# Scores of two groups at once, with the low part of k as row tiles, transposes in out's bank, and later w_out loads

## The diff under test

Scores: k_hi by q_mix first, then k_lo by the high part of q alone, as products of 64 rows, the two heads in the two halves of the array. From slot 40 (round 2) on, the scores of two groups are issued together, in both bank pairs. The transposes of tiles 1 to 8 go to out's bank, four chunks at a time, the second four after the first have been split; the output product waits for both. Half of tile 0's first output product moves from round 1 to round 2. The w_in load is issued one slot later and the w_out load two, and the slots of the w_out splits, and the chunks of each round, are dealt out anew.

```diff
-TURN = {1: (3, 1), 2: (4, 1), 6: (1, 1), 7: (1, 1)}
+TURN = {1: ((3, 1), (3, 1)), 2: ((4, 1), (6, 0)), 6: ((0, 1), (2, 0)), 7: ((0, 1), (2, 0))}
-OUT_0 = {1: {(8, 0): (0, 1, 2), (10, 0): (3, 4, 5), (11, 0): (6, 7)},
...
+OUT_0 = {1: {(10, 0): (0, 1), (11, 0): (2, 3)},
...
-OUT_TILE_0 = {(0, 0): (0, 1, 2, 3), (1, 0): (4, 5), (2, 0): (6, 7)}
+REST_0 = {(0, 0): (4, 5, 6), (1, 0): (7,)}
+REST_1 = {(2, 1): (0, 1, 2), (3, 0): (3, 4, 5, 6, 7)}
...
-WOUT_SLOT = [21, 25, 28, 29, 31, 33, 35, 36]
+WOUT_SLOT = [21, 25, 27, 31, 32, 35, 36, 38]
+DOUBLE = ROUND[2]
...
-            return s_ps[group % 2 if group < FIRST_BATCH else 0]
+            return s_ps[0 if FIRST_BATCH <= group < DOUBLE else group % 2]
...
-        def lnt_ps(t):
-            return h_ps if t == 0 else s_ps[1]
+        def lnt_ps(t, g):
+            if 0 < t < TAIL - 1:
+                return out_ps
+            return (h_ps if t == 0 else s_ps[1])[:, g, :]
...
-                if slot in WIN_SLOT[:-1]:
-                    load_win(WIN_SLOT.index(slot) + 1)
+                if slot - 1 in WIN_SLOT[:-1]:
+                    load_win(WIN_SLOT.index(slot - 1) + 1)
...
-                if slot in WOUT_SLOT[:-2]:
-                    load_wout(WOUT_SLOT.index(slot) + 2)
+                if slot - 2 in WOUT_SLOT[:-2]:
+                    load_wout(WOUT_SLOT.index(slot - 2) + 2)
...
-                keys = slice(g * QT, (g + 1) * QT)
-                for e in range(2):
-                    dst = score_bank(group)[0:QT, e, 0:S]
...
-                        q = q_mix[j][:, e, :]
-                        pe.matmul(dst, k_lo[j][:, e, keys], q, start=True, stop=False)
-                        last = pe.matmul(dst, k_hi[j][:, e, keys], q, start=False, stop=True)
-                last.then_inc(scores_done, 1)
+                parts = []
+                for i in range(group, group + count):
+                    keys = slice(i % NQ * QT, (i % NQ + 1) * QT)
+                    parts += [(keys, e, score_bank(i)[0:QT, e, 0:S], slice(e * D, (e + 1) * D)) for e in range(2)]
...
+                for keys, e, dst, own in parts:
+                    pe.matmul(dst, k_hi[j][:, e, keys], q_mix[j][:, e, :], start=True, stop=False)
+                for keys, e, dst, own in parts:
+                    last = pe.matmul(dst, k_lo[j][own, keys], q_mix[j][own, e, :], start=False, stop=True)
+                    if e == 1:
+                        last.then_inc(scores_done, 1)
...
-            def transpose_ln(t):
+            def transpose_ln(t, g):
                 pe.wait_ge(ln_ready, t + 1)
...
+                if 0 < t < TAIL - 1:
+                    if g == 0:
+                        pe.wait_ge(out_copied, 2 * t)
+                    else:
+                        pe.wait_ge(lnt_split, 2 * t + 1)
...
+                    if n == 0 and c == 0 and 0 < t < TAIL - 1:
+                        pe.wait_ge(lnt_split, 2 * t + 2)
+                    elif n == 0 and c % 4 == 0:
...
-                scores(slot)
+                if slot < DOUBLE:
+                    scores(slot, 1)
+                elif slot % 2 == 0:
+                    scores(slot, 2)
```

More of the change, by code:

```diff
@@ L42 @@
              26: [(4, 0)], 27: [(4, 1)], 28: [(5, 0), (5, 1)]}
-IN_0 = {1: {(0, 0): (0, 1), (2, 0): (2, 3), (3, 0): (4, 5)},
[3 rows of a table removed]
-TURN = {1: (3, 1), 2: (4, 1), 6: (1, 1), 7: (1, 1)}
-IN_1 = {1: {(4, 0): (0, 1), (6, 0): (2, 3), (7, 0): (4, 5)},
[3 rows of a table removed]
-OUT_0 = {1: {(8, 0): (0, 1, 2), (10, 0): (3, 4, 5), (11, 0): (6, 7)},
[3 rows of a table removed]
-OUT_1 = {1: {},
[3 rows of a table removed]
-OUT_TILE_0 = {(0, 0): (0, 1, 2, 3), (1, 0): (4, 5), (2, 0): (6, 7)}
+IN_0 = {1: {(0, 0): (0,), (2, 0): (1, 2), (3, 0): (3,), (4, 0): (4, 5)},
[3 rows of a table added]
+TURN = {1: ((3, 1), (3, 1)), 2: ((4, 1), (6, 0)), 6: ((0, 1), (2, 0)), 7: ((0, 1), (2, 0))}
+IN_1 = {1: {(6, 0): (0, 1), (7, 0): (2, 3), (8, 0): (4, 5)},
[3 rows of a table added]
+OUT_0 = {1: {(10, 0): (0, 1), (11, 0): (2, 3)},
[3 rows of a table added]
+OUT_1 = {1: {},
[3 rows of a table added]
+REST_0 = {(0, 0): (4, 5, 6), (1, 0): (7,)}
+REST_1 = {(2, 1): (0, 1, 2), (3, 0): (3, 4, 5, 6, 7)}
 def form(t):
@@ L70 @@
 H_SLOT = [max(IN_TILE_0)] + [ROUND[t] + max(IN_1[form(t)])[0] for t in range(1, TAIL)]
-TURN_SLOT = [ROUND[t] + TURN[form(t)][0] for t in range(1, TAIL)]
-OUT_0_SLOT = [ROUND[t] + max(OUT_0[form(t)])[0] for t in range(1, TAIL)]
-OUT_1_SLOT = [ROUND[2] + max(OUT_TILE_0)[0]] + [ROUND[t + 1] - 1 for t in range(2, TAIL)]
+TURN_SLOT = [[ROUND[t] + TURN[form(t)][g][0] for t in range(1, TAIL)] for g in range(2)]
+OUT_0_SLOT = [ROUND[2] + max(REST_0)[0]] + [ROUND[t] + max(OUT_0[form(t)])[0] for t in range(2, TAIL)]
+OUT_1_SLOT = [ROUND[2] + max(REST_1)[0]] + [ROUND[t + 1] - 1 for t in range(2, TAIL)]
 WIN_SLOT = [3, 7, 11, 15, 19, 23]
-WOUT_SLOT = [21, 25, 28, 29, 31, 33, 35, 36]
+WOUT_SLOT = [21, 25, 27, 31, 32, 35, 36, 38]
 FIRST_BATCH = NQ * PLAIN + NQ
+DOUBLE = ROUND[2]
 def split_slot(n):
@@ L107, in build @@
         k_hi = [sb(f"k_hi{j}", [128, 2, S], F32R) for j in range(2)]
-        k_lo = [sb(f"k_lo{j}", [128, 2, S], F32R) for j in range(2)]
+        k_lo = [sb(f"k_lo{j}", [128, S], F32R) for j in range(2)]
         v = [sb(f"v{j}", [QT, 2, NQ, D]) for j in range(2)]
@@ L222, in lnt_of @@
                 return tuple(w[g][:, :, :].rearrange("p e s -> p (e s)")[:, 0:4 * TT].rearrange("p (c n) -> p c n", n=TT)
-                             for w in (q_mix, k_lo))
+                             for w in (q_mix, k_hi))
             return tuple(w[:, 4 * g:4 * g + 4, :] for w in (lnt_hi, lnt_lo))
         def score_bank(group):
-            return s_ps[group % 2 if group < FIRST_BATCH else 0]
+            return s_ps[0 if FIRST_BATCH <= group < DOUBLE else group % 2]
         def h_of(t):
             return s_ps[1] if t == 1 else s_ps[0] if t > TAIL and t % 2 else h_ps
-        def lnt_ps(t):
-            return h_ps if t == 0 else s_ps[1]
+        def lnt_ps(t, g):
+            if 0 < t < TAIL - 1:
+                return out_ps
+            return (h_ps if t == 0 else s_ps[1])[:, g, :]
         def out_bank(t, n):
@@ L356, in split_k @@
                 pool.wait_ge(qk_rounded, splits_until(n, e))
-                pool.tensor_tensor(k_lo[j][:, e, :], k_raw[e][:, :], f32(k_hi[j][:, e, :]),
+                own = slice(e * D, (e + 1) * D)
+                pool.tensor_tensor(k_lo[j][own, :], k_raw[e][own, :], f32(k_hi[j][own, e, :]),
                                    ALU.subtract).then_inc(qk_split, 1)
             def split_q(n, e):
-                j, low = n % 2, slice(D, 2 * D)
+                j, other = n % 2, slice((1 - e) * D, (2 - e) * D)
                 pool.wait_ge(qk_split, splits_until(n, e) - 1)
-                pool.tensor_tensor(q_mix[j][low, e, :], q_raw[e][low, :], f32(q_mix[j][low, e, :]),
+                pool.tensor_tensor(q_mix[j][other, e, :], q_raw[e][other, :], f32(q_mix[j][other, e, :]),
                                    ALU.subtract).then_inc(qk_split, 1)
@@ L482, in round_lnt @@
                 act.copy(lnt_of(t, g)[0],
-                         lnt_ps(t)[:, g, :].rearrange("p (c n) -> p c n", n=TT)).then_inc(lnt_rounded, 1)
+                         lnt_ps(t, g)[:, 0:4 * TT].rearrange("p (c n) -> p c n", n=TT)).then_inc(lnt_rounded, 1)
             def copy_out(t, n):
@@ L489, in copy_out @@
                 if t == 0:
-                    act.wait_ge(wout_split, FC)
+                    act.wait_ge(wout_split, FC - 1)
                 act.copy(out_sb[n], out_bank(t, n)).then_inc(out_copied, 1)
@@ L509, in _ @@
                     exp_h(H_SLOT.index(slot))
-                if slot in TURN_SLOT:
-                    round_lnt(TURN_SLOT.index(slot), 0)
-                    round_lnt(TURN_SLOT.index(slot), 1)
+                for half in range(2):
+                    if slot in TURN_SLOT[half]:
+                        round_lnt(TURN_SLOT[half].index(slot), half)
                 if slot in OUT_0_SLOT:
@@ L643, in split_lnt @@
                 hi, lo = lnt_of(t, g)
-                dve.tensor_tensor(lo, lnt_ps(t)[:, g, :].rearrange("p (c n) -> p c n", n=TT), f32(hi),
+                dve.tensor_tensor(lo, lnt_ps(t, g)[:, 0:4 * TT].rearrange("p (c n) -> p c n", n=TT), f32(hi),
                                   ALU.subtract).then_inc(lnt_split, 1)
@@ L687, in _ @@
                     split_wout(WOUT_SLOT.index(slot - 1))
-                if slot in TURN_SLOT:
-                    split_lnt(TURN_SLOT.index(slot), 0)
-                    split_lnt(TURN_SLOT.index(slot), 1)
+                for half in range(2):
+                    if slot in TURN_SLOT[half]:
+                        split_lnt(TURN_SLOT[half].index(slot), half)
             split_lnt(TAIL - 1, 0)
@@ L706, in _, with scores @@
         def _(pe):
-            def scores(group):
-                n, g, j = group // NQ, group % NQ, group // NQ % 2
+            def scores(group, count):
```

(69 more changed lines are left out.)

## What the kernel has to compute

```python
# q, k, v: (4, 12, 448, 64); w_in (768, 1024), w_out (1024, 768), g_ln (1024), all float32
scores = cap * np.tanh(q @ k.T / np.sqrt(64) / cap)          # per head, 448 x 448
attn = np.exp(scores - max); attn = attn / (attn.sum(-1) + 1e-9)
x = (attn @ v)                                               # heads side by side: 1792 x 768
h = x @ w_in                                                 # 1792 x 1024
e = np.exp(h - h.max(-1)); solu = h * e / (e.sum(-1) + 1e-9)
ln = (solu - solu.mean(-1)) / np.sqrt(solu.var(-1) + 1e-6) * g_ln
out = ln @ w_out                                             # 1792 x 768
```

## Baseline

| | |
|---|---|
| time, median of 3 runs | 440.21 us (438.74 to 440.9) |
| the profiled execution | 440.98 us, span 439.2 us |
| busy over the span | TensorE 420.7, VectorE 289.3, ScalarE 254.5, GpSimd 184.2 us |
| window 62 to 130 us, busy of 68 us | TensorE 60.50, VectorE 59.14, ScalarE 46.69, GpSimd 45.33 us |
| window 190 to 250 us, busy of 60 us | TensorE 60.00, VectorE 38.76, ScalarE 36.36, GpSimd 29.51 us |
| granted TensorE clock | 1.00 in all windows but 62 to 130 us, where it is 0.95 |
| scores from pair 6 on, k_lo and k_hi | 144 products each, busy 54.1 and 53.2 us |

### Its profile

How to read it: one execution, slowest core, us unless ns; L and a number is a source line. 1 busy time by engine, 2 the same in 40 slices (tenths; PEclk the granted TensorE clock), 3 DMA queues, 4 the chain that set the end, 5 groups by cost and what they waited for, 6 DMA issues and landing times.

```text
span 439.2 us, 5988 instructions
## 1 busy us (share of the span) xinstructions
PE 420.7 (96%) x2116; PEld 314.6 (72%) x2116; DVE 289.3 (66%) x479; ACT 254.5 (58%) x291; POOL 184.2 (42%) x210
## 2 busy tenths in 40 slices
PE   4799999859999999999999999999999999999997
PEld 1233366547677769778687777876877878889997
DVE  6788899999666947656676666676676650654440
ACT  5999897745686657466464646667556612122221
POOL 2087746858763373561735608356080003220000
PEclk9999999988999999999999999999999999999999
DMA  7846531364332331231322313223210000001011
GB/s 218 210 139 215 152 112 57 104 176 137 107 116 67 105 100 43 82 102 50 96 59 82 102 40 93 75 81 103 63 40 19 18 19 36 1 0 38 18 37 54
DMA packets 25902, 36.97 MB, mean 84 GB/s; under 512 B 4368, under 2 KB 24080, under 8 KB 25872
## 3 DMA queue, kind: packets, MB, share of 16 engines
q1 hardware_dynamic: 25728, 36.59, 28.1%
q10 hardware_dynamic: 144, 0.00, 0.0%
HBM read 31.07 MB, written 5.51 MB: 83 GB/s over the span
## 4 chain that ended last, share of the span: by engine, by line
PE 83%; DVE 11%; issue 2%; ACT 2%; DMA 1%; SPq 0%; DVEq 0%; ACTq 0%
PE pv_ps L742 14%; PE out_ps L818 8%; PE h_ps L782 7%; PE out_ps L820 7%; PE out_ps L819 7%; PE h_ps L784 7%; PE h_ps L783 7%; PE s_ps L730 5%; PE s_ps L731 5%; DVE tile_sum L554 4%; PE s_ps L727 4%; PE s_ps L794 3%; DVE wout_lo L607 2%; ACT p L451 1%; PE pv_ps L820 1%
## 5 line engine op out<-in xcount | busy, mean ns | idle before, releaser
L451 ACT ACTIVATE p<-s_ps,cap_sb 112x896 f32<-112x896 f32 x96 | 96.3, 1003 | 76.8 <-PE s_ps L731 69.0
L554 DVE TRANSPOSE_TENSOR_REDUCE tile_sum<-p 128x28 f32<-128x896 f32 x96 | 105.9, 1105 | 34.1 <-ACT p L457 33.6
L457 ACT ACTIVATE p<-p,cap_sb 112x896 f32<-112x896 f32 x96 | 109.1, 1137 | 3.0
L742 PE MATMUL pv_ps<-p,v 112*64 112x448 f32 x384 | 77.5, 545 | 0.0
L818 PE MATMUL out_ps<-wout_hi,lnt_lo 128*128 128x384 f32 x168 | 58.8, 350 | 0.4 <-ACT out_rows L491 0.4
L730 PE MATMUL s_ps<-q_mix,k_lo 128*112 128x448 f32 x144 | 54.1, 376 | 5.1 <-POOL q_mix L363 4.8
L820 PE MATMUL out_ps<-wout_hi,lnt_hi 128*128 128x384 f32 x168 | 57.3, 341 | 0.0
L819 PE MATMUL out_ps<-wout_lo,lnt_hi 128*128 128x384 f32 x168 | 57.3, 341 | 0.0
L742 PEld LDWEIGHTS pv_ps<-p,v 112*64 112x64 f32 x384 | 25.4, 136 | 42.8 <-issue 42.5
L782 PE MATMUL h_ps<-win_hi,x_lo 128*128 128x512 f32 x132 | 54.8, 415 | 0.5 <-POOL x_lo L396 0.5
L731 PE MATMUL s_ps<-q_mix,k_hi 128*112 128x448 f32 x144 | 53.2, 369 | 0.0
(11 more groups left out here) (114 smaller groups left out, 660.3 us busy)
## 6 DMA issues: line engine op xcount, KB each, us to landing
q_raw<-qT SPq DMA_DIRECT2D x72, 112.0 KB, 2.6
k_raw<-kT SPq DMA_DIRECT2D x72, 112.0 KB, 2.6
v<-vP SPq DMA_DIRECT2D x48, 112.0 KB, 2.2
out<-out_rows SPq DMA_DIRECT2D x28, 192.0 KB, 1.9
solu<-w_in SPq DMA_DIRECT2D x6, 512.0 KB, 3.7
out_rows<-w_out SPq DMA_DIRECT2D x4, 384.0 KB, 3.2
wout_odd<-w_out SPq DMA_DIRECT2D x4, 384.0 KB, 3.3
x_ring<-qT SPq DMA_DIRECT2D x6, 224.0 KB, 3.2
```

What stands on the lines that cost most here:

```text
L451: act.activation(p[group % PROBS][0:QT, :, :], score_bank(group)[0:QT, :, 0:S], ACT.Tanh, scale=cap_sb[0:QT, 3:4]).then_inc(tanh_done, 1)
L457: act.activation(rows, rows, ACT.Exp, bias=cap_sb[0:QT, 4:5], scale=cap_sb[0:QT, 1:2]).then_inc(exp_done, 1)
L554: dve.tensor_reduce(tile_sum[:, g, :], p[group % PROBS][:, :, :].rearrange("p e (b j) -> p (e b) j", j=32), AX.X, ALU.add, apply_transpose ...
L742: last = pe.matmul(pv_ps[e * D:(e + 1) * D, 0:S], v[n % 2][:, e, g, :], probs[0:QT, e, :], start=(g == 0), stop=(g == NQ - 1))
```

## A guess before measuring

TensorE was taken to bind from about 130 us, with gaps before. Off: 4.8, 0.6 and 0.7 us; added: 2.0 and 0.6 us, making -3.5 us; about 1 us given back leaves -2.5 us: 437.7 us, range 432 to 444.

## On the chip

The kernel now needs 3.4% more time.

| | before | after |
|---|---|---|
| time, median | 440.21 us (438.74 to 440.9) | 454.97 us (453.68 to 455.88) |
| ratio, 95% interval | | 1.0338 (1.03 to 1.0375) |
| profiled execution, span | 440.98, 439.2 us | 453.68, 451.9 us |
| busy: TensorE, VectorE, ScalarE, GpSimd | 420.7, 289.3, 254.5, 184.2 us | 424.9, 289.4, 253.4, 185.3 us |
| window 190 to 250 us, TensorE busy of 60 us | 60.00 | 58.22 |

The change made the kernel 3.4% slower. The busy time of the k_lo products falls from 54.1 to 26.4 us, yet TensorE as a whole is busy for 4.2 us more and waits more. Most of that fall is a matter of counting: busy time counts a stretch in which products overlap once, and the products of a group now stand in a row.

What follows compares the result with a forecast made beforehand.

Steps and rivals of the forecast that it cites:

- reading of the score products: Scores: row tiles save 0.40 us per pair of groups, changing shape costs 0.38 us; 0.6 us gained over 28 pairs.
- a wait of 4.8 us at the start: TensorE's longest wait inside the kernel, for q_mix, goes because the w_out loads come two slots later: 4.8 us off.
- waits for the transposed halves: Output chunks waiting for both transposed halves may give back about 1 us, turning -3.5 us into -2.5 us.
- the way to the other side: Out's bank serialises copy, transposes, rounding and products: about 1 us stall in each of eight rounds, 446 us; slower 0.27.
- 2.0 us for the single groups: Scores of 16 single groups before the pairs: each saves 0.20 us, pays 0.38 us; 2.0 us added, part in gaps.
- The two small waits near 112 us: TensorE waits at 112 us in the early stretch, 0.7 us together, taken off the total.
- the change of shape: Entering and leaving row tiles around the k_lo products of a group costs TensorE 0.38 us.
- the prediction's 0.6 us for them: Two stretches of transposes add some 0.6 us, an estimate.

## Looking back

### Why the prediction was wrong

The prediction was 437.7 us (432 to 444), a small gain; measured were 454.97 us against 440.21 us. Its reading of the score products held. Two steps failed: its sum has no term for waits between the two halves of an output product, which cost about 9 us, and it took a wait of 4.8 us at the start off the total, where nothing was gained and the load order cost 4.6 us.

**The main cause: the two halves of each output product stand back to back in one bank.** In the kernel before, the first half's last chunk and the second half's first chunk were in different slots, with a slot's scores between them, and ScalarE's copy ran during those. Now the scores of two groups are issued together in every second slot, and the new tables put the second half right behind the first. TensorE stops eight times for the copy, which takes 0.48 us; the profile counts 5.0 us of waits, and by the steps around it one stop of 0.57 us costs some 0.84 us, so about 7 us in all (an estimate). With only the tables changed, so that the scores of a pair lie between the halves, the kernel took 445.11 us, ratio 1.0132 to the kernel before in place of 1.0338: about 9 us, the largest part of the loss, and the waits were gone. The trace gives 8.1 us of it from round 2 on (337.6 against 329.5 us), stops and one tanh wait of 0.9 us among them; the rest is not told apart from the scatter of runs. The Trainium skill says in "TensorEngine Tiling (Array Packing)", PSUM Bottleneck, that the copy out of PSUM may become the bottleneck after a 4x speedup of TensorE by tiles. That is not what these runs show: the copy takes 0.48 us before and after, and with the low part of k over 128 rows again the same eight stops, 5.0 us, remain. The copy became a limit by its place in the order.

The prediction had put "about 1 us" on waits for the transposed halves; those (for lnt_lo, the transposed tile's low part) measured 1.4 us. As the way to the other side it had named stalls of about 1 us in each of eight rounds in out's bank, with nothing gained at the start. They came, eight of them, but through the output halves; the sum itself holds nothing for them. Its 446 us for that case does not add up either: eight such stalls on 440.2 us make 448 us, and with its own 2.0 us for the single groups some 450 us. The step that failed: the new dealing out of the output chunks stands in the sum only as waits for the transposes, and not as what now lies between a bank's last write and its next first write.

**The order of loads: a gain of 4.8 us was expected; the start lost 4.6 us.** The prediction took the wait of 4.79 us for q_mix (the split q) off the total. Put alone into the kernel before, the later w_out loads cut this wait to 1.46 us and gained nothing: 441.85 us beside 438.61 us, ratio 1.0059 (1.0035 to 1.0083). A wait of 3.05 us for tanh appeared one group of scores later, since ScalarE's tanh stands behind an exp that waits for VectorE, busy for 6.90 of 7 us from 96 to 103 us. A wait on a stretch that another engine limits was counted as if TensorE alone limited it. And the prediction passed over the other load: issuing each w_in load one slot later made GpSimd wait 4.13 us for w_in and TensorE 4.17 us for x_lo (the low part of x). The nine products behind that wait took 4.0 us at a granted clock of 0.51, where nine steps of 0.23 us make 2.1 us. The two small waits near 112 us, 0.7 us in all, that the prediction took off gave way to one of 3.81 us for q_mix. The later w_in loads alone put back gave 449.84 us, ratio 1.0251 (1.0219 to 1.0282): 3.8 us of the 4.6 us that the whole start is worth (with load slots, splits of w_out, tables of round 1 and tile 0's first output product as before the kernel took 448.78 us, ratio 1.0234, 1.0206 to 1.0261). The other 0.8 us lie within the intervals; what else the start costs was not taken apart.

**The row tiles: right, and no large part of the loss.** The prediction said that what half the columns save is eaten by the change of shape, 0.02 us gained per pair of groups, and that a single group loses 0.18 us. With the low part of k over 128 rows again the kernel took 454.28 us, ratio 1.0346 (1.0321 to 1.0371), the same as with row tiles; the trace gives 1.64 us with and 1.66 us without for the scores of a pair and what follows. The net held; the two parts that it was made of, 0.40 us saved and 0.38 us paid, measured 0.21 and 0.19 us. For a single group the trace gives 1.23 us with and 1.03 us without. The prediction's 2.0 us for the 16 of them are hardly seen in the time (the stretch with them took 55.4 and 55.1 us), because the kernel without row tiles waited longer there, 6.47 against 4.95 us. The Trainium skill states in "TensorEngine Tiling (Array Packing)", Key Properties, that a change of tiling mode drains TensorE. By that rule k_lo products between full products gain less than their columns, and the trace agrees: the four step 0.59 us in place of 0.80 us, and the steps on either side are 0.09 us and 0.10 us longer.

**What is left.** With the old start and the halves apart, and scores, row tiles and transposes in out's bank as changed, the kernel took 440.38 us, ratio 1.0046 (1.0027 to 1.0064). So the core of the change is worth about nothing, slightly less than nothing, and the loss came from where the work around it was put. Whether these 1.9 to 2.0 us are the single groups, the transposes in out's bank (the prediction's 0.6 us for them was not measured by itself) or what is left of the waits is not shown.

### What to carry to other kernels

When two products use one bank in turn, ask of every new order what lies between the last product of one and the first of the next; a copy of 0.48 us that 0.8 us of scores used to cover costs 0.8 us at each place where nothing does, and the profile before the change shows no wait there. Before taking a wait off the total, look at who would be late next: where another engine is nearly full, the wait moves. Judge small tiles by the time from the product before them to the second product behind them, not by busy time: here the busy time of four products fell from 0.97 to 0.67 us and that time stayed, 1.64 against 1.66 us; where only two such products stand together, that time grew from 1.03 to 1.23 us.

### What the runs showed of the hardware

A wait costs more than its column: 0.57 us of waiting at the bank made a step of 0.91 us, and the next step was 0.28 us, where 0.17 to 0.18 us is usual for both.

Three long waits of TensorE were followed by a lower clock. In the changed kernel the granted clock is 0.51 from 69 to 76 us, behind the wait of 4.17 us, and 0.66 from 112 to 117 us, behind the wait of 3.81 us; in the kernel before it is 1.00 in both and 0.51 from 96 to 103 us, behind the wait of 4.79 us. Of the two levels, 1.2 and 2.4 GHz, the lower shows there in steps of 0.32 us for 384 columns, where 0.17 to 0.18 us is usual. With the old start and the halves of the output products apart, the longest wait of TensorE between 62 and 130 us was 1.97 us, and the clock was 1.00 in all of that stretch.

And the same early stretch, 12 to 20 us, had a clock of 1.00 in some profiled executions and 0.79 in others, with the first group of pair 6 about 1.6 us later: the changed kernel had 1.00, and the same kernel with only later tables of the output product changed had 0.79, over code that is the same in both up to there.
